# Attention and two mixture layers on one core: more of the top-32 masks on GpSimd, and two of them between the halves of the normalised rows

### What does this kernel compute?

```python
scores = scale * np.matmul(q, k.transpose(0, 1, 3, 2))     # 2 batches, 8 heads, 576 rows, head size 64
kth = np.partition(scores, -32, axis=-1)[..., -32:-31]
scores = np.where(scores >= kth, scores, -1000000000.0)     # the mask of the top 32 of each row
attn = np.exp(scores - np.max(scores, axis=-1, keepdims=True))
attn = attn / (np.sum(attn, axis=-1, keepdims=True) + 1e-09)
x = np.matmul(attn, v)          # to 1152 rows x 512
...
h = np.maximum(x @ w1[e], 0.0)  # 8 experts, 512 -> 1024 -> 512, weighted by a balanced gate
ye = h @ w2[e]
...                             # then a last layer 512 -> 2048 -> 512
```

### Which lines change?

The odd heads of tile 3 are masked by GpSimd instead of VectorE; their four masks are put into GpSimd's order. VectorE's first operation on the first heads of tile 4 now waits for the mask four heads before. In tiles 1 and 2 the mask of head 1 is put between the two halves of the normalised rows of the tile before; it stood behind both.

```diff
-        POOL_ALL, POOL_TILES = MIX - 2, MIX - 1
+        POOL_ALL, POOL_TILES = MIX - 2, MIX
@@ pair_masked, VectorE
                         if op == 0 and isinstance(T, int) and T == PARKED:
                             dve.wait_ge(park_copied, h + 1)
+                            if h < 4:
+                                wait_masked(dve, T, h - 4)
@@ tile_with_chunks, GpSimd
                     hidden_low(expert, f)
+                    if isinstance(T, int) and (T, h) == (MIX, 1):
+                        mask(T - 1, 7)
@@ GpSimd's order
             normalised(0, 0, reused=False)
+            mask(1, 1)
             normalised(0, 1, reused=False)
-            mask(1, 1)
             queries_low(2)
@@
             normalised(1, 0)
+            mask(2, 1)
             normalised(1, 1)
-            mask(2, 1)
             queries_low(3)
@@
             normalised(2, 0)
             normalised(2, 1)
             chunk_a(*chunk_at(3, 3))
+            mask(3, 1)
             hidden_low(*chunk_at(3, 4))
             x_low(2)
             split_lo(9, 1)
             chunk_a(*chunk_at(3, LAG))
+            mask(3, 3)
             for h in range(LAG + 1, H):
                 chunk_a(*chunk_at(3, h))
+            mask(3, 5)
             tile_with_chunks(MIX)
```

### What did one profiled run look like?

One profiled execution on the slowest core, in us unless ns is written; L12 is line 12 of the kernel. 1 busy time (PEld: TensorE's weight loads), 2 busy tenths in 40 slices (PEclk: granted clock), 3 DMA queues, 4 the chain that ended last, 5 costly groups with the idle time before them and its releaser, 6 DMA issues.

```text
span 1221.2 us, 19517 instructions
## 1 busy us (share of the span) xinstructions
PE 1187.4 (97%) x6644; PEld 1063.7 (87%) x6644; DVE 871.3 (71%) x1551; ACT 684.6 (56%) x1228; POOL 649.7 (53%) x402
## 2 busy tenths in 40 slices
PE   6789999999999999999999999999999999999998
PEld 5677889999999998899888998899888988998877
DVE  7989997989888961456756555655565647887876
ACT  7767766667777764442343333333333337888776
POOL 4866966566565668753487666666666630000000
PEclk8989999999999999999999999999999999999999
DMA  8124334232342323332232232212222122222230
GB/s 181 27 78 129 124 107 146 84 122 92 116 127 88 113 89 103 121 112 70 88 119 95 69 95 69 87 60 94 69 89 74 43 65 85 70 70 87 87 129 35
DMA packets 148391, 113.15 MB, mean 93 GB/s; under 512 B 30689, under 2 KB 122849, under 8 KB 148321
## 3 DMA queue, kind: packets, MB, share of 16 engines
q1 hardware_dynamic: 148320, 112.24, 29.3%
HBM read 105.14 MB, written 7.08 MB: 92 GB/s over the span
## 4 chain that ended last, share of the span: by engine, by line
PE 90%; DVE 5%; POOL 2%; issue 2%; ACT 0%; DMA 0%; POOLq 0%; DVEq 0%
PE ps L1105 17%; PE ps L934 16%; PE ps L947 15%; PE ps L1166 14%; PE ps L1289 8%; PE ps L1233 8%; PE ps L819 4%; DVE top L1765 2%; DVE work L1767 2%; PE ps L799 2%; PE ps L763 2%; POOL s_sb L2279 1%; PE ps L814 1%; POOL e_sb L2282 1%; POOL w_lo L2198 0%
## 5 line engine op out<-in xcount | busy, mean ns | idle before, releaser
L2198 POOL TENSOR_TENSOR w_lo<-w_raw,w_hi 128x1024 fp32r<-128x1024 f32 x90 | 219.9, 2443 | 131.8 <-ACT w_hi L1316 68.4
L1316 ACT ACTIVATE w_hi<-w_raw 128x1024 fp32r<-128x1024 f32 (+1 forms) x172 | 179.8, 1046 | 0.4 <-DMA w_raw<-in_k 0.4
L1765 DVE MAX8 top<-work 128x8 f32<-128x576 f32 x216 | 152.4, 747 | 0.0
L934 PE MATMUL ps<-x_hi,w_hi 128*128 128x384 f32 (+3 forms) x384 | 128.7, 335 | 1.1 <-POOL x_lo L2193 1.0
L934 PE MATMUL ps<-x_hi,w_lo 128*128 128x384 f32 (+3 forms) x384 | 127.4, 332 | 0.0
L934 PE MATMUL ps<-x_lo,w_hi 128*128 128x384 f32 (+3 forms) x384 | 127.3, 331 | 0.0
L1105 PE MATMUL ps<-w_hi,h_lo 128*128 128x512 f32 x296 | 117.1, 396 | 0.0
L1105 PE MATMUL ps<-w_lo,h_hi 128*128 128x512 f32 x296 | 116.9, 395 | 0.0
L1105 PE MATMUL ps<-w_hi,h_hi 128*128 128x512 f32 x296 | 115.3, 390 | 0.0
L1767 DVE MATCH_REPLACE8 work<-top,work 128x576 f32<-128x576 f32 x144 | 105.9, 743 | 0.0
L1922 DVE SCALAR_TENSOR_TENSOR h_lo<-m_r,h_hi 128x384 fp32r<-128x384 f32 x96 | 94.2, 999 | 14.5 <-ACT h_hi L1624 14.2
(11 more groups left out here) (212 smaller groups left out, 3270.7 us busy)
## 6 DMA issues: line engine op xcount, KB each, us to landing
w_raw<-in_moe_w SPq DMA_DIRECT2D x288, 256.0 KB, 2.9
w_raw<-in_moe_w_in SPq DMA_DIRECT2D x32, 256.0 KB, 2.7
w_raw<-in_moe_w_out SPq DMA_DIRECT2D x32, 256.0 KB, 2.9
spill<-y_out SPq DMA_DIRECT2D x5, 768.0 KB, 4.3
y_in<-spill SPq DMA_DIRECT2D x5, 768.0 KB, 4.4
vones<-in_v SPq DMA_DIRECT2D x8, 256.0 KB, 5.9
q_parts<-in_q SPq DMA_DIRECT2D x8, 256.0 KB, 4.0
out<-acc SPq DMA_DIRECT2D x8, 256.0 KB, 2.6
```

Of the source, the lines that this page charges most:

```text
L934: last = nc.tensor.matmul(ps[:, bank, 0:w], wt[:, s, 0, c * P:(c + 1) * P], xt[:, c, token:token + w], start=(n == 0), stop=(n == len(term ...
L1316: return nc.scalar.activation(dst, src, ACT.Copy)
L1765: last = v_.max(top[:, b, op // 2, :], src)
L2198: g_.tensor_tensor(w_lo[:, s, :, :].rearrange("p a n -> p (a n)"), w_raw[:, s, :, :].rearrange("p a n -> p (a n)"), w_hi[:, s, :, :].rearr ...
```

### How fast was the old version?

| what | us |
| --- | --- |
| median of three runs | 1223.32 |
| profiled execution, its own time | 1223.74 |
| its span in the trace | 1221.2 |
| TensorE (PE) busy | 1187.4 (97%) |
| VectorE (DVE) busy | 871.3 (71%) |
| ScalarE (ACT) busy | 684.6 (56%) |
| GpSimd (POOL) busy | 649.7 (53%) |
| one mask on GpSimd: comparison, multiplication | 1.72, 1.41 |
| one low part of a weight block on GpSimd (`w_lo`) in tile 3 | 2.40 to 3.01 |
| one mask on VectorE (L1761), median size in the middle of tile 3 | 0.80 to 1.37 |
| chain that ended last: TensorE, VectorE, GpSimd | 90%, 5%, 2% |

### Faster or slower?

Run time stayed within half a per cent, up by 0.3%.

The changed kernel took 1226.84 us (median of 12 runs, 1224.25 to 1229.73) against 1223.26 us for the kernel before (median of 12 runs). The ratio is 1.003 with a 95% interval from 1.0019 to 1.0041: it became slower, by about 3.6 us. The profiled execution took 1225.71 us (1223.74 before) and its span is 1223.6 us against 1221.2, that is 2.4 us more.

The account below looks back on a forecast made before the run. TensorE was taken as the bound from about 125 us on. With tile 2's gain cancelled in tile 3, -3.8 + 0.45 + 2.2 gave about -1.2 us: 1222.0 us, between 1218.8 and 1224.3 us.

Parts of the forecast that it names:

- the gain in tile 1: Tile 1: GpSimd's mask of head 1, moved between the halves, ends 3.3 us earlier; 3.8 us gain counted for TensorE.
- a further 2.7 us in tile 2: Tile 2: the same move of the mask brings TensorE some 2.7 us more, which tile 3 takes away.
- the time of head 1's mask in tile 3: Tile 3: mask ends near 158.9 us, TensorE wanted it at 158.45; cancels tile 2's gain and costs 0.45 us.
- head 3's mask: Tile 3: behind other GpSimd work, it ends near 174.8 us against 172.12, costing 2.2 us more.
- the strongest way to the slower side: Tile 3: stall before head 3's mask grows, TensorE runs slowly behind it; some 3 us more, ending near 1225.5 us.
- what does not matter: Tile 3: masks of heads 5 and 7 come in time; VectorE's lead is worth nothing there, TensorE being the bound.

### Why was the prediction wrong?

**The cause.** The kernel became slower because GpSimd masked heads 1 and 3 of tile 3 too late in its fixed order. TensorE, which is the bound there, stood 2.57 and 2.12 us for them, and ran at half clock behind the second wait. With GpSimd's order alone altered, so that these two masks stand earlier, the same work took 1220.35 us, 2.4 us under the kernel before (1222.77 us beside it), where the whole change took 1226.84, 3.6 us above it (1223.26 beside it). With VectorE keeping these two masks the kernel took 1219.69 us.

The starts of TensorE's transposes show what was gained and lost, after minus before: -3.84 us at tile 3, head 0 (150.82 against 154.66); -1.12 at head 1 (157.33 against 158.45); -1.65 at head 2 (165.01 against 166.66); +0.66 at head 3 (172.78 against 172.12); +2.26 at head 4 (181.65 against 179.39), and +2.24 at 212.61 us. So head 1 cost 2.7 us, half a microsecond came back through a faster low term of x, the attention's output (1.31 us on GpSimd against 1.90), head 3 cost 2.3, and the slow clock behind it 1.6. Nothing later changes the sum; the span is 2.4 us longer.

**Right: the gain in tile 1.** The forecast put it at 3.8 us, since VectorE's wait of 3.77 us for scores limits it to that. VectorE was 3.83 us ahead there (81.72 against 85.55 us) and TensorE 4.12 us when tile 2 began. The two moves alone made the kernel 3.1 us faster (1219.68 against 1222.77 us), its profiled span 4.0 us shorter. That TensorE's lead at the start of tile 3 was 3.84 us, so close to the 3.8, is in part luck: some 0.3 us had been lost in tile 2. TensorE also ran at full clock behind the short wait that is left, where the long one had left it slow: the four transposes took 0.66 us against 1.11. Little of that lasted: a lead of 5.33 us (72.58 against 77.91 us) fell to 4.16 at the next mask, which waits for VectorE's values (74.88 against 79.04 us).

**Wrong: a further 2.7 us in tile 2.** Starts of TensorE's transposes in tile 2, heads 0 and 3, in the kernel before:

```profile
107.37 0.60 PE L799 MATMUL ps<-ident,e_sb 128*128 128x128 f32 x4
...
126.38 0.60 PE L799 MATMUL ps<-ident,e_sb 128*128 128x128 f32 x4
```

The same two in the changed kernel, and between them a wait for ScalarE:

```profile
103.25 0.60 PE L799 MATMUL ps<-ident,e_sb 128*128 128x128 f32 x4
...
109.88 0.66 PE L741 MATMUL ps<-ident,q_parts 128*128 128x128 f32 x4 [1.63 <-ACT p_rest L1316]
...
122.52 0.60 PE L799 MATMUL ps<-ident,e_sb 128*128 128x128 f32 x4
```

The move in tile 2 did end the mask earlier (105.78 us against 112.69, of which 3.6 come from VectorE's lead out of tile 1), and the wait of 1.44 us for it is gone. But TensorE then waited 1.63 us for a copy by ScalarE, and the low term of x waited 2.58 us for ScalarE instead of 1.08. TensorE's lead was 4.12 us at head 0 and 3.86 at head 3: nothing of the move lasted. In the kernel with the two moves alone the lead grew from 4.15 to 4.65 us between the same places and was 3.85 at head 1 of tile 3, so there too it was gone by then. The forecast followed the mask and did not look at what ScalarE has to deliver next. This miss does not change the sum, for the forecast let head 1's mask in tile 3 take the 2.7 us back.

**Wrong, and the main miss: the time of head 1's mask in tile 3.** It was said that VectorE, freed of a mask and its wait, would bring the reciprocals 2.9 us sooner, and that the mask would take back only 0.45 us beyond the gain of tile 2. The forecast had the mask end near 158.9 us on the time scale of the kernel before; less the 3.8 us gained in tile 1 that is 155.1 us. It ended at 157.28. VectorE was early, but it then waited 1.71 us for the output of tile 2 that ScalarE copies, and that copy waits for TensorE's product of the probabilities and the values. In the kernel before, the copy (ScalarE) and the row sums that read it (VectorE):

```profile
153.49 0.28 ACT L1316 ACTIVATE o_sb<-ps 128x130 f32<-128x130 f32 x1 [1.35 <-PE ps L819]
...
154.59 0.15 DVE L1774 TENSOR_SCALAR rsum<-o_sb 128x4 f32<-128x4 f32 x1
```

There the copy had ended at 153.77 us, 0.8 us ahead of VectorE's sums at 154.59. So only 0.8 of the 2.9 us could be had. The step that failed is the one that moved an instruction forward by what its own engine had saved, with its second input not looked at.

**About right: head 3's mask.** A further 2.2 us were forecast and 2.3 measured. The mask's inputs were there long before: VectorE was done with the scores at 157.2 us and ScalarE with the exponentials at 160.4, but GpSimd began at 169.52, behind the low term of x, two weight parts and a hidden part (low terms of weights and of hidden values). The Trainium skill, page "PSUM — Partial Sum Buffer", section "Engine vs sequencer instructions", states that the queues of ScalarE, VectorE and GpSimd are strict FIFO; the trace agrees, with 9.1 us between the last input and the start, in which GpSimd did the work that stands ahead and once stood idle for 1.07 us (up to 166.16 us) rather than begin the mask.

**Wrong: the clock left out of the sum.** That TensorE might run slowly behind this stall stood in the forecast as the strongest way to the slower side, at some 3 us. It happened in the profiled run: the granted clock was 0.57 from 172.78 to 176.60 us, mostly the 1.2 GHz level, and cost 1.6 us. The forecast's sum counted it with nothing. (Its price for that way, some 3 us on top of 1222.0, makes 1225.0 and not the 1225.5 it names.)

The corrected sum is -3.8 + 2.7 - 0.5 + 2.3 + 1.6 = +2.3 us, against +2.4 in the span; its terms are read from the same two executions, so that they add up says where the time went and is no second proof. The medians differ by 3.6 us. The runs of the changed kernel spread over 5.5 us; the two fastest (1224.25 and 1224.33) had a mean granted clock of 0.992, the two slowest (1229.73 and 1229.34) 0.985 and 0.986. That the clock makes the rest of the difference in the other runs is likely, but only one run has a trace here, and it stays open. How much of the slow clock belongs to the first of the two stalls was not tried by itself.

**Right: what does not matter.** The masks of heads 5 and 7 come in time, and VectorE's lead is worth nothing here: the kernel with these two masks on GpSimd took 1219.69 us, the one with all four on VectorE 1219.68.

### What carries over to other kernels?

Where an engine works in a fixed order, ask of each instruction moved to it not only what it takes but what stands in front of it and when its reader wants it: the same four masks cost 6 us at one place (1228.82 against 1222.77 us, both without the moves in tiles 1 and 2) and 0.7 us at another (1220.35 against 1219.68 us, both with them). A wait for another engine is the place to put work whose inputs are ready; a mask put into such a gap of 2.67 us, in tile 1, made nearly all of the gain here, by the trace; the two moves were not run one by one. And when an engine is made faster, look up when the other inputs of its next instruction come: a lead of 2.9 us was worth 0.8, because the second input had been 0.8 us early before.

### What did the runs show of the hardware that was not expected?

The length of a wait alone does not tell whether TensorE's clock falls. After 2.57 us of waiting at 157.33 us the granted clock stayed at 1.00 (155 to 165 us). After 2.12 us at 172.78 it was at half for most of 4 us: 0.57 from 172.78 to 176.60. What differed is what came before: the engine had been busy 14.76 of the 15 us up to 155, but 7.55 of the 10 us from 155 to 165 and 5.57 of the 7 from 165 to 172. Whether the clock would have fallen behind the second wait without the first is not shown: no kernel here has the second alone. In tile 1 of the same kernel the engine was busy 5.41 of the 7 us from 72 to 79, with two shorter waits, and the clock stayed at 1.00.

Nor does the same wait cost the same each time. Behind the wait of 4.26 us in tile 1 the granted clock of the kernel before was 0.50 until 74 us, 0.59 from 74 to 75 and 1.00 after; in the kernel with the masks of tile 3 alone, whose tile 1 is the same, it was 0.50 until 72, 0.81 from 72 to 73 and 1.00 after. The second was 1.04 us ahead at the transpose behind that wait (67.52 against 68.56 us) and 1.70 at the next (77.34 against 79.04).

On GpSimd the comparison of one tensor with a value per row (1.72 us) took longer than the multiplication of two tensors of the same size (1.41 us), in all 23 masks (1.71 to 1.73 and 1.40 to 1.44). VectorE does both in one instruction, in 0.80 to 1.37 us in tile 3 of the kernel before.
